# Two attention stages and two MLPs on one core: x loaded transposed, h folded into its transpose, squares turned by VectorE, stacks by DMA

## The diff under test

x arrives only transposed; TensorE turns it into tokens on partitions for the sums of h (before, it arrived as tokens and was turned the other way, but for one group). h is folded over quarters, divided and transposed by one set of matmuls against a scaled fold matrix. The scores of x against h are turned, as 32x32 squares, by VectorE's transpose, exponentials and normalisation run on whole groups inside the loop at listed steps, and the stacks are put together by 16 small DMAs per chunk from SyncE, in place of transposes by TensorE and a copy by ScalarE (chunk 0 is still made the old way). y's upper part is written by ScalarE from PSUM directly. The output has one PSUM bank (5) in place of two, and VectorE copies it out as the last of a step's splits. ScalarE writes the rounded relu in every step, as before (HI_BY_ACT is past the last one).

```diff
+    S2_AT = {1: (0, 10), 2: (2, 3), 3: (3, 3), 4: (4, 3), 5: (8, 3), 6: (9, 3)}
+    SCORES_AT = ((0, 0), (0, 11), (2, 4), (3, 4), (4, 4), (8, 4), (9, 4))
+    EXP_AT = ((0, 3), (0, 14), (5, 4), (5, 4), (5, 4), (10, 4), (10, 4))
+    NORM_AT = ((0, 4),) + tuple((4 * g - 1, 2) for g in range(1, GROUPS))
+    HI_BY_ACT = CHUNKS * TILES
...
-        S2_BANK = (2, 3, 2, 7, 3, 2, 3, 2)
-        H1_BANK, H2_BANK, Y_BANK, OUT_BANK = (0, 1), (2, 3), (4, 7), (5, 6)
+        S2_BANK, H2_BANK, Y_BANK, OUT_BANK = 6, (2, 3), (4, 7), 5
...
 # sync
+            for q in range(QUARTERS):
+                sp.dma_start(x_t_q[:, q, tokens(0)], x_t_dram[:, q, tokens(0)]).then_inc(x_quarter_loaded[q], 16)
+            load_x(1)
+            load_x(2)
+            load_x(3)
             sp.dma_start(w_out1_sb[:, :], w_out1).then_inc(w_out1_loaded, 16)
+            load_x(4)
+            load_x(5)
+            load_x(6)
+            sp.dma_start(w_in2_sb[:, :], w_in2).then_inc(w_in2_loaded, 16)
             sp.dma_start(w_in1_sb[:, :], w_in1).then_inc(w_in1_loaded, 16)
-            sp.dma_start(w_in2_sb[:, :], w_in2).then_inc(w_in2_loaded, 16)
             sp.dma_start(w_out2_sb[:, :], w_out2).then_inc(w_out2_loaded, 16)
...
+            for i in range(CHUNKS + 2):
+                t = i - 2
+                if exists(t):
+                    sp.wait_ge(out_copied, t + 1)
+                    sp.dma_start(out_chunks[t, :, :], out_sb[:, t % 2, :]).then_inc(out_stored[t % 2], 16)
+                c = i + 1
+                if exists(c):
+                    g = c // 4
+                    first = c * BLOCK - GROUPS2[g][0]
+                    sp.wait_ge(stack_turned, 2 * (g + 1))
+                    if c >= 2:
+                        sp.wait_ge(h1_ready, (c - 1) * TILES)
+                    for s in range(4):
+                        for q in range(QUARTERS):
+                            source = (hi_t, lo_t)[s // 2]
+                            sp.dma_start(a_stack[s * M:(s + 1) * M, c % 2, q * BLOCK:(q + 1) * BLOCK].bitcast(fp32),
+                                         source[q * M:(q + 1) * M, first:first + BLOCK]).then_inc(stack_loaded[c % 2], 16)
...
 # tensor, in the loop
+                        if i >= 1 and p == 0:
+                            pe.wait_ge(stack_loaded[i % 2], 256 * stacks_before(i))
...
+                    for g in range(1, GROUPS):
+                        if S2_AT[g] == (i, p):
+                            s2(g)
...
-                        if f == 0 and (not isinstance(t, int) or t >= 2):
-                            pe.wait_ge(out_copied, t - 1)
+                        if t >= 1 and f == 0:
+                            pe.wait_ge(out_copied, t)
...
-                    if p == STEP_STACK and exists(i + 1):
-                        turn_pack(i + 1, 1 - half)
...
 # scalar, in the loop
-                        nc.scalar.copy(y_sb[:, :], ps[:, Y_BANK[1 - half], 0:TOK]).then_inc(y_copied, 1)
+                        nc.scalar.copy(y_hi[:, (i - 1) % 2, :], ps[:, Y_BANK[(i - 1) % 2], 0:TOK]).then_inc(y_hi_ready, 1)
...
-                    if p == STEP_STACK and exists(i + 1):
-                        stack_copy(i + 1, 1 - half)
+                    for g in range(GROUPS):
+                        if EXP_AT[g] == (i, p):
+                            exp2(g)
...
 # vector, in the loop, in the order of a step
...
-                    if p == STEP_OUT and exists(i - 2):
-                        dve.wait_ge(out_ready, i - 1)
...
-                        nc.vector.tensor_copy(out_sb[:, half, :], ps[:, OUT_BANK[half], 0:TOK]).then_inc(out_copied, 1)
...
+                    t, f = behind(i - 1, p, LAG_IN2)
+                    if exists(t):
+                        dve.wait_ge(gelu_ready, t * TILES + f + 1)
+                        nc.vector.tensor_tensor(gelu_lo[:, f % DEPTH, :], gelu[:, f % DEPTH, :],
+                                                gelu_hi[:, f % DEPTH, :].bitcast(fp32), ALU.subtract).then_inc(gelu_split, 1)
                     if p == STEP_OUT and exists(i - 2):
+                        t = i - 2
+                        dve.wait_ge(out_ready, t + 1)
+                        if t >= 2:
+                            dve.wait_ge(out_stored[t % 2], 16 * (t // 2))
+                        nc.vector.tensor_copy(out_sb[:, t % 2, :], ps[:, OUT_BANK, 0:TOK]).then_inc(out_copied, 1)
+                    for g in range(GROUPS):
+                        prepare_scores(g, since(SCORES_AT[g], i, p))
+                        normalise(g, since(NORM_AT[g], i, p))
```

More of the change, by code:

```diff
@@ new lines, in attention_moe_kernel @@
+        probs = sb("probs", [BLOCK, 2, 4 * 128], fp32, early)
+        scores_t = sb("scores_t", [128, 2, WIDE], fp32, early)
+        early.close()
+        leaky = sb("leaky", [128, DEPTH, TOK], fp32)
+        relu_hi = sb("relu_hi", [128, DEPTH, TOK], fp32r)
+        relu_lo = sb("relu_lo", [128, DEPTH, TOK], fp32r)
+        sb("rest_of_stage1", [128, (2 * QUARTERS * 4 * C + 2 * 4 * 128 + 2 * WIDE) - 3 * DEPTH * TOK], fp32)
+        early = ExitStack()
+        w_out1_sb = sb("w_out1_sb", [128, HIDDEN], fp32, early)
@@ L111, in attention_moe_kernel @@
+        w_in2_sb = sb("w_in2_sb", [128, HIDDEN], fp32, early)
+        w_out2_sb = sb("w_out2_sb", [128, HIDDEN], fp32, early)
         early.close()
@@ L115, in attention_moe_kernel @@
         gelu_lo = sb("gelu_lo", [128, DEPTH, TOK], fp32r)
-        y_sb = sb("y_sb", [128, TOK], fp32)
+        sb("rest_of_weights", [128, 3 * HIDDEN - 3 * DEPTH * TOK], fp32)
+        early = ExitStack()
+        w_in1_sb = sb("w_in1_sb", [128, HIDDEN], fp32, early)
+        early.close()
         y_hi = sb("y_hi", [128, 2, TOK], fp32r)
@@ L218, in exists, with since, stacks_before, h1_bank @@
         def exists(chunk):
[L219 to L257, removed]
+            return 0 <= chunk < CHUNKS
+        def since(begin, i, p):
+            return (i - begin[0]) * TILES + p - begin[1]
+        def stacks_before(c):
+            return (c + 1) // 2
+        def h1_bank(n):
+            return n % 4 if n < TILES + 4 else n % 2
+        def h1_before(n):
+            return max((k for k in range(max(0, n - 8), n) if h1_bank(k) == h1_bank(n)), default=None)
         block = ctx.enter_context(nc.Block())
@@ L262, in _, with load_x @@
         def _(sp):
+            def load_x(g):
+                sp.dma_start(x_t_q[:, :, tokens(g)], x_t_dram[:, :, tokens(g)]).then_inc(x_loaded[g], 16)
             sp.dma_start(inducing_sb[:, :], inducing_transposed).then_inc(ind_loaded, 16)
[L264 to L274, removed]
+            for q in range(QUARTERS):
+                sp.dma_start(x_t_q[:, q, tokens(0)], x_t_dram[:, q, tokens(0)]).then_inc(x_quarter_loaded[q], 16)
@@ L351, in s1, with turn_x @@
-            def s1(g):
-                if g in X_T_LOADED:
-                    pe.wait_ge(x_t_loaded[g], 16)
-                if g >= 1:
-                    pe.wait_ge(exp1_ready, g)
-                for q in range(QUARTERS):
-                    if g not in X_T_LOADED:
-                        pe.wait_ge((x_t_even, x_t_odd)[q % 2], 2 * turned_before(g) + q // 2 + 1)
-                    last = nc.tensor.matmul(ps[q * M:(q + 1) * M, S1_BANK, 0:n_tokens(GROUPS1[g])], inducing_sb[:, :],
-                                            x_t_q[:, q, tokens(GROUPS1[g])], start=True, stop=True)
+            def turn_x(g, q):
+                if g == 0:
+                    pe.wait_ge(x_quarter_loaded[q], 16)
+                elif q == 0:
+                    pe.wait_ge(x_loaded[g], 16)
+                k = g * QUARTERS + q
+                if k >= len(X_BANK):
+                    before = k - len(X_BANK)
+                    pe.wait_ge((x_even_copied, x_odd_copied)[before % 2], before // 2 + 1)
+                for j in range(n_blocks(g)):
+                    t = (GROUPS1[g][0] + j) * BLOCK
+                    last = nc.tensor.transpose(ps[0:BLOCK, X_BANK[k % len(X_BANK)], j * C:(j + 1) * C],
+                                               x_t_q[:, q, t:t + BLOCK], ident[:, :])
+                last.then_inc(x_turned, 1)
@@ L361, in s1 @@
+            def s1(g):
+                if g >= 1:
+                    pe.wait_ge(x_loaded[g], 16)
+                if g >= 2:
+                    pe.wait_ge(exp1_ready, g - 1)
+                for q in range(QUARTERS):
+                    last = nc.tensor.matmul(ps[q * M:(q + 1) * M, S1_BANK[g % 2], 0:n_tokens(g)], inducing_sb[:, :],
+                                            x_t_q[:, q, tokens(g)], start=True, stop=True)
                 last.then_inc(s1_ready, 1)
             def turn_p1(g):
-                first, end = GROUPS1[g]
@@ L365, in turn_p1 @@
                 pe.wait_ge(exp1_ready, g + 1)
-                for b in range(first, end):
-                    last = nc.tensor.transpose(ps[0:BLOCK, P1_BANK, (b - first) * 128:(b - first + 1) * 128],
-                                               scores_t[:, b * BLOCK:(b + 1) * BLOCK], ident[:, :])
```

(260 more changed lines are left out.)

496 lines of the change are left out of this document (214 added, 282 removed).

## What the kernel has to compute

```python
def mab(q, kv):                      # x: 12480 x 128, inducing: 32 x 128
    s = scale * (q @ kv.T)
    s = s - s.max(-1, keepdims=True)
    a = np.exp(s)
    a /= a.sum(-1, keepdims=True) + 1e-09
    return a @ kv
h = mab(inducing, x)                 # 32 x 128
z = mab(x, h)                        # 12480 x 128
u = z @ moe_w_in                     # 128 -> 2048
y = np.maximum(0.01 * u, u) @ moe_w_out
v = y @ moe2_w_in                    # 128 -> 2048
out = (v * (1 / (1 + np.exp(-1.702 * v)))) @ moe2_w_out
```

## The kernel as it stood

| | |
|---|---|
| median of 3 runs | 1000.3 us |
| profiled execution: time / span | 998.19 us / 996.4 us |
| PE busy | 973.0 us (98%) |
| ACT busy | 865.2 us (87%) |
| DVE busy | 652.1 us (65%) |
| POOL busy | 25.6 us (3%) |
| chain that ended last | PE 93%, DMA 3%, ACT 2%, DVE 1% |
| DMA moved | 18.80 MB, mostly in the first 50 us |

### Profiler output for the unedited kernel

The page is one execution under the profiler, slowest core; times in us unless marked ns, Lnnn a source line. Parts: engine busy times, 40 slices in busy tenths (PEclk is TensorE's granted clock), DMA queues, the critical chain, the costliest instruction groups (busy, mean ns, idle before and its releaser), DMA issues.

```text
span 996.4 us, 12799 instructions
## 1 busy us (share of the span) xinstructions
PE 973.0 (98%) x4757; PEld 819.2 (82%) x4757; DVE 652.1 (65%) x1177; ACT 865.2 (87%) x1778; POOL 25.6 (3%) x38
## 2 busy tenths in 40 slices
PE   7689999999999999999999999999999999999998
PEld 4446888888888888888888888888888888888887
DVE  3277766667667666766766676676666667667654
ACT  3359999989999999999999999999999999999986
POOL 0080000000000000000000000000000000000000
PEclk9889999999999999999999999999999999999999
DMA  9700000000000000000000000000000000000000
GB/s 208 260 1 1 1 11 11 0 11 11 1 11 11 11 1 11 11 1 11 10 2 9 11 11 1 11 11 1 11 11 10 1 10 11 1 11 11 9 3 21
DMA packets 9689, 18.80 MB, mean 19 GB/s; under 512 B 835, under 2 KB 8515, under 8 KB 8635
## 3 DMA queue, kind: packets, MB, share of 16 engines
q1 hardware_dynamic: 9627, 17.98, 6.1%
HBM read 11.58 MB, written 6.39 MB: 18 GB/s over the span
## 4 chain that ended last, share of the span: by engine, by line
PE 93%; DMA 3%; ACT 2%; DVE 1%; SPq 1%; issue 0%; DVEq 0%
PE ps L539 9%; PE ps L519 9%; PE ps L518 9%; PE ps L541 9%; PE ps L517 9%; PE ps L540 9%; PE ps L474 9%; PE ps L476 9%; PE ps L475 9%; PE ps L490 9%; DMA x_blk<-x_blocks 3%; PE ps L452 1%; ACT leaky L611 1%; ACT relu_hi L612 1%; SPq L268 0%; PE ps L347 0%
## 5 line engine op out<-in xcount | busy, mean ns | idle before, releaser
L761 DVE TENSOR_TENSOR gelu_lo<-gelu,gelu_hi 128x480 fp32r<-128x480 f32 x416 | 273.7, 658 | 190.9 <-ACT gelu_hi L630 190.2
L740 DVE TENSOR_TENSOR relu_lo<-leaky,relu_hi 128x480 fp32r<-128x480 f32 x416 | 275.7, 663 | 104.6 <-ACT relu_hi L612 102.6
L629 ACT ACTIVATE gelu<-ps 128x480 f32<-128x480 f32 x416 | 240.0, 577 | 81.6 <-PE ps L541 80.1
L612 ACT ACTIVATE relu_hi<-ps 128x480 fp32r<-128x480 f32 x416 | 248.2, 597 | 0.0
L611 ACT ACTIVATE leaky<-ps 128x480 f32<-128x480 f32 x416 | 243.7, 586 | 1.3 <-PE ps L490 1.3
L630 ACT ACTIVATE gelu_hi<-ps 128x480 fp32r<-128x480 f32 x416 | 237.5, 571 | 0.0
L474 PE MATMUL ps<-relu_lo,w_out_hi 128*128 128x480 f32 x416 | 161.9, 389 | 0.5 <-DVE relu_lo L740 0.5
L539 PE MATMUL ps<-y_lo,w_in_hi 128*128 128x480 f32 x416 | 158.4, 381 | 0.4 <-ACT gelu_hi L630 0.4
L476 PE MATMUL ps<-relu_hi,w_out_hi 128*128 128x480 f32 x416 | 158.4, 381 | 0.0
L490 PE MATMUL ps<-a_stack,g_stack 128*128 128x480 f32 x416 | 158.0, 380 | 0.0
L475 PE MATMUL ps<-relu_hi,w_out_lo 128*128 128x480 f32 x416 | 158.0, 380 | 0.0
(11 more groups left out here) (85 smaller groups left out, 636.6 us busy)
## 6 DMA issues: line engine op xcount, KB each, us to landing
out_chunks<-out_sb SPq DMA_DIRECT2D x26, 240.0 KB, 2.0
x_blk<-x_blocks SPq DMA_DIRECT2D x4, 960.0 KB, 15.9
w_out_sb<-w_out SPq DMA_DIRECT2D x2, 1024.0 KB, 28.1
w_in_sb<-w_in SPq DMA_DIRECT2D x2, 1024.0 KB, 32.5
x_blk<-x_blocks SPq DMA_DIRECT2D x8, 240.0 KB, 5.4
x_t<-x_transposed SPq DMA_DIRECT2D x1, 960.0 KB, 22.4
x_blk<-x_blocks SPq DMA_DIRECT2D x1, 480.0 KB, 27.5
inducing_sb<-inducing_transposed SPq DMA_DIRECT2D x1, 16.0 KB, 1.8
```

The lines of the kernel that those rows point to most:

```text
L612: nc.scalar.activation(relu_hi[:, p % DEPTH, :], h1, ACT.Prelu, alpha=SLOPE).then_inc(relu_ready, 1)
L740: nc.vector.tensor_tensor(relu_lo[:, p % DEPTH, :], leaky[:, p % DEPTH, :], relu_hi[:, p % DEPTH, :].bitcast(fp32), ALU.subtract).then_inc ...
L761: nc.vector.tensor_tensor(gelu_lo[:, f % DEPTH, :], gelu[:, f % DEPTH, :], gelu_hi[:, f % DEPTH, :].bitcast(fp32), ALU.subtract).then_inc( ...
```

## Forecast, written ahead of the run

TensorE, 98% busy, was taken to set the loop's pace, so its waits and added work count: 1000.3 + 41 + 5 + 7 - 8.5 - 11 - 6 = about 1028 us, 8 times in 10 between 1012 and 1042.

## Timing with the edit

The edit cost 4.0% of the run time.

The changed kernel takes 1039.5 us (median of 4 runs, 1038.0 to 1043.0) against 999.7 us for the kernel before on the same chip: ratio 1.0404, 95% interval 1.0373 to 1.0435. It is slower, inside the forecast range but 11 us above the forecast value.

The account below looks back on a forecast made before the run.

Parts of the forecast that it names:

- That TensorE would wait about 1.65 us in each of 25 chunks: At each chunk's first matmul into the single output bank, TensorE waits some 1.65 us for VectorE's copy of the chunk before.
- The strongest way to the other side: VectorE runs early enough to hide the output copy behind TensorE's other matmuls: about 987 us; faster by over 0.2%: 0.07.
- The sum of this term, 41 us: TensorE's waits for the output copy, some 1.65 us in each of twenty-five chunks, add 41 us.
- Exponentials amid gelus, 7 us: In iterations 5 and 10, two table loads of 1.28 us each time beside the exponentials, some 7 us added after slack.
- Score matmuls of five groups inside full iterations, 5 us: Five score groups of 1.0 us each lie in full iterations instead of the first one, adding 5 us.
- Transposes of the pack, 8.5 us gained: TensorE's four transposes of the pack in each chunk fall away, 0.34 us a chunk, gaining 8.5 us.
- Start of the loop, 11 us sooner: The loop's first matmul moves from 63.97 to near 53 us, with w_in1 landing near 48 us: 11 us gained.
- The stacks' DMAs "should land in time": The DMAs that make the stacks have half an iteration, over 15 us, and should land in time.
- The first two iterations 6 us shorter, with work taken off ScalarE: The first two iterations, bound by ScalarE, lose eight score copies and most exponentials, gaining 6 us.

## Review

### Why the prediction was right on the outcome and short by 11 us

**Main cause: the output's single PSUM bank, with VectorE's copy out of it last in the step.** Each chunk's first output matmul waits for that copy. With two banks again, and the copy still last, the changed kernel takes 988.4 us in place of 1039.5: the single bank costs 51.1 us. With one bank and the copy moved up ahead of VectorE's gelu_lo subtraction it takes 1011.4 us, so 28 us of the 51 come from the copy's place in the step; with two banks the copy may be last, and TensorE has no wait for it. One bank and the late copy put into the kernel before took it from 999.0 to 1045.3 us. Everything else in the change together is a gain of 10.6 us (988.4 against 999.0).

- **That TensorE would wait about 1.65 us in each of 25 chunks: right.** Two starts of TensorE lie 1.88 us apart across the wait instead of 0.22, 1.66 us more. The strongest way to the other side, that the copy would hide behind TensorE's matmuls, failed because the copy is made to follow a subtraction that follows the gelu of the same step; even with the copy moved ahead of that subtraction two starts lie 0.63 us apart.
- **The sum of this term, 41 us, was mis-sized: it is 51.** This is the step of the prediction that was off: it priced 25 equal waits and nothing behind them. From the trace of the changed kernel: 25 regular waits of 1.66 us make 41.5 us; the matmul after each wait costs 0.11 us more than usual, 2.8 us; three waits were longer than the rest (3.18 us twice, after the table loads, and 2.38 us at the end of the kernel, against 1.51), together 4.2 us; and after two of those three the matmuls stood 0.40 us apart, at the 1.2 GHz level, for some 3 us, at a cost of about 1.5 us each (the time of those matmuls less the same number at 0.218 us). That is 51.5 us, against 51.1 between the two kernels' times.
- **Exponentials amid gelus, 7 us: the size met, in part by luck.** The forecast put two table loads beside the exponentials into each of two iterations, and priced them as if they had nothing to do with the bank; the loads took the 1.28 us each that it gave them. In the changed kernel the two iterations are 4.8 and 2.7 us longer than the others, 7.5 together. With two output banks they lose only 1.7 and 0.95 us (the chunk's copy comes 3.34 and 2.66 us late, and the next 1.65 and 1.71 us early). With one bank the delay of ScalarE goes on through VectorE's subtraction and copy into TensorE's wait, so most of the 7.5 us is part of the 51. The Trainium skill, "ScalarE: Activation LUTs", section "What ACT_TABLE_LOAD costs", gives 1283 ns for the load and about 1380 ns of drain beside it; the load's row agrees (1283 ns), and no drain shows: the gelu_hi before ended at 229.97 us, the load began at 229.99, and the exponentials at 231.28.
- **Score matmuls of five groups inside full iterations, 5 us: right.** With two banks the four iterations between output copies that hold such a group and no exponentials are 0.8 to 1.2 us longer than the others.
- **Transposes of the pack, 8.5 us gained: right, slightly more.** 35.26 us a chunk before, 34.87 with two banks: 0.39 us x 25 = 9.8 us.
- **Start of the loop, 11 us sooner: under-sized, it is 17.5 us in the trace of the changed kernel.** The estimate took the weights w_in1 to land near 48 us; they landed at 29.8. The new loads ran at 344 GB/s in the first 25 us, the old at 207, and the first product of the loop came at 46.45 us instead of 63.97. The size is uncertain: of the three other traces of kernels with the same start, one began at 46.5 us and two at 50.5 and 50.6.
- **The stacks' DMAs "should land in time": wrong for chunk 1, right for all later ones.** Sixteen DMAs went out one after the other, 0.63 us each from 64.0 us on; TensorE waited 6.9 us for the last, and its granted clock was 0.50 from 71 to 80.5 us. With half of them issued from GpSimd the wait was 1.8 us, that stretch at the lower clock was gone, and the time was 1035.2 us.
- **The first two iterations 6 us shorter, with work taken off ScalarE: wrong.** From the first product to the first output copy took 78.4 us (124.80 - 46.45), 69.7 before; 1.2 us of it is the later place of the copy in its step. With the shorter DMA wait it took 71.5 us, so most of the excess hangs on that wait, but the forecast gain did not come even then. What set the pace had changed: in the changed kernel's chain from 46.45 to 64 us VectorE has 72% (its relu_lo subtraction 39%, the rest mostly the score work it took over) and ScalarE 15%.

So the terms beside the bank were forecast to -13.5 us and came to -10.6, which is luck in part: the start gave 6.5 us more than forecast, the first two iterations lost 8.6 where 6 were to be gained, and the others lie between. The error of the total lies mostly in the bank's term.

### What to carry to other kernels

When an accumulator loses its second PSUM bank, trace the chain from its last matmul to its first free moment through the queue of the engine that empties it: here a copy of 0.65 us cost 1.77 us a chunk with one dependent subtraction ahead of it and 0.54 us with the copy first (chunks 36.65, 35.41 and, with two banks, 34.87 us apart), and the two delays of ScalarE, 3.3 and 2.7 us at the copy, were passed on in full. A wait that repeats should be priced by the distance between matmul starts, not by the idle time in the wait list, with the restart and a possible stretch at the lower clock added. A change that bundles gains with one such wait is worth taking apart: giving the second bank back turned about +40 us into -10.6.

### What the hardware showed that was not expected

- Two waits of equal length, 3.18 us, ended differently in one execution: after the one at 241.16 us the granted clock was 0.66 over 240 to 245 us, with matmuls 0.40 us apart (the 1.2 GHz level) in place of 0.22 (2.4 GHz); after the one at 430.41 us it stayed at 1.00. After a wait of 2.38 us near the end, matmuls also went to 0.40 us apart; after none of the regular waits of about 1.5 us did the clock fall (1.00 from 85 to 240 and from 245 to 1012 us). With the copy moved up, the clock fell after one wait of 2.25 us (0.83 over 420 to 430 us) and not after another (1.00 from 95 to 420 us). The Trainium skill, "TensorE: Matmul & The Clock Gate", section "What's actually happening", says that the activity monitor runs free of the kernel's start, so that the point of a change of the clock varies; the two waits of 3.18 us fit that, but do not show it to be the reason.
- In the first 25 us, mostly loads of x, DMA moved 344 GB/s with x transposed in rows of 1920 bytes onto 128 partitions (DMA engines 94% busy), and 207 GB/s with x as tokens on 120 partitions (95% busy). The cause is open.
- A small DMA between SBUF tiles (32 rows of 480 bytes) took 0.59 us of SyncE's queue in the median (0.51 at least) and landed after 1.8 us; a set of sixteen took 10 us to issue (64.0 to 74.1 us), so its price is in the issuing.
